# Key sums and numerators of linear attention: one product of 128 stationary columns, or a pair of 64 on the two halves of a bank's partitions

## The chip, the cores and the metric

The kernel runs on one core of one Trainium2 chip. The metric is the device time of one execution in microseconds (us); lower is better. TensorE is called PE, its weight loads PEld, VectorE DVE, ScalarE ACT, GpSimd POOL and SyncE SP.

## The reference

Three stages follow one another. Only the first is touched: linear attention over 4 batches, 8 heads, 576 positions and 64 dimensions per head.

```python
def phi(x):                       # 64 dimensions -> 128 projections -> 256 features
    proj = np.einsum('bhsd,df->bhsf', x, w_phi)
    proj = proj - np.max(np.abs(proj), axis=-1, keepdims=True)
    return np.concatenate([np.exp(proj), np.exp(-proj)], axis=-1)
q_p, k_p = (phi(q), phi(k))
kv = np.einsum('bhsf,bhsd->bhfd', k_p, v)          # key sums, 256 x 64 a head
z = np.sum(k_p, axis=2)
num = np.einsum('bhsf,bhfd->bhsd', q_p, kv)        # numerators
den = np.einsum('bhsf,bhf->bhs', q_p, z)[..., None] + 1e-06
return (num / den)
```

The result, 2304 rows of 512, goes through a gated dense block (512 to 1536 and back, with RMS norm) and then through a router that sends each row to one of 8 expert networks. All values are float32.

## The kernel before

Everything runs in one program: attention, then the dense block in six blocks of 384 rows, then the experts in steps of 128 rows.

Attention takes the batches one after another. The first and the last are written out, the two in between are a loop on each engine. The 576 positions of a batch are cut into four tiles of 128 and a last one, `TAIL`, of 64; the last tile holds two heads side by side on the partitions, so that it has half as many pairs of heads. A batch has ten units: five tiles of keys (`u` from 0 to 4), then five tiles of queries. Each unit goes through this pipeline, in which the steps of several units interleave:

- `transpose_raw` (PE, line 319) turns two heads at a time into `psT`; ACT copies the high part (line 454), DVE the rest (line 529).
- `project` (PE, line 333) makes the projections in `psP` by three products each, of fp32 values in reduced form (fp32r).
- DVE takes the largest magnitude (line 537) and subtracts it (line 558) into `phi`; ACT takes both exponentials (lines 462, 464).
- For a key tile, `sum_kv` adds the tile's part of the key sums. `phi` is the stationary operand (128 positions by 128 features), and `v_one`, 64 values and a column of ones per head, is the moving one, 65 columns. The output is 128 partitions (features) by 65. The sums of 8 heads and 2 halves of features `c` lie in three banks, `psKV`; `kv_at` says where. A full tile has 16 such products (line 368), in plain fp32. The last tile has two heads stacked on its partitions; for three of its pairs of heads one product of 130 moving columns serves both heads (line 355, 6 products), for the fourth there are 4 products of 65 (line 360). `start` is set only on the first product of a bank in a batch.
- After the last key tile DVE and ACT copy the three banks into `kvf` (lines 570, 468).
- For a query tile, `transpose_phi` (PE, line 386) turns `phi` into the `psKV` banks, ACT copies it into `phiT` (line 476), and `numerators` (line 404) multiplies: `phiT` is stationary (128 features by the tile's positions), 65 columns of `kvf` are moving, and two products, one per half of the features, add into `psX`. A full tile has 16 such products; the last tile has 16 with only 64 stationary columns, all of which write partitions 0 to 63.
- DVE divides (lines 576, 578, 585) and SP stores the rows.

On PE the order of a batch is fixed in `batch`: for each unit `u`, first `project` of unit u + 2, then `sum_kv` of this unit (or `transpose_phi` and `numerators`), with `transpose_raw` of unit u + 4 between. PE's order is what sets the sequence of everything around the change; the semaphores `kv_done`, `num_done` and `qt_done` tell DVE and ACT how far it is.

Of the kernel before, what the change touches and what calls it, by code (L numbers as in the profile page):

```python
# [20 lines left out]
def attention_moe_program(nc, q, k, v, w_phi, w_gate, w_val, w_out, rms_g,  # L21
# [3 lines left out]
    FEAT = w_phi.shape[1]  # L25
# [3 lines left out]
    P = 128  # L29
    DV = D + 1  # L30
# [13 lines left out]
    HH = H // 2  # L44
# [6 lines left out]
    HALVES = 2  # L51
# [9 lines left out]
    with top:  # L61
        def sb(ctx, name, shape, dt=F32):
            return ctx.enter_context(nc.sbuf_tensor(name, shape, dt))

        def ps(ctx, name):
            return ctx.enter_context(nc.psum_tensor(name, [P, 512], F32))
# [35 lines left out]
        with mctx:  # L102
# [31 lines left out]
            with actx:  # L134
                k_nat = sb(actx, "k_nat", [P, NJ, H, D])
                q_nat = sb(actx, "q_nat", [P, NJ, H, D])
                v_one = sb(actx, "v_one", [P, NJ, H, DV])
# [6 lines left out]
                phi = sb(actx, "phi", [P, 2, H, 2, FEAT])  # L144
                phiT = sb(actx, "phiT", [P, H, 2, P])
                kvf = sb(actx, "kvf", [P, H * 2 * DV])
# [7 lines left out]
                psKV = [ps(actx, f"psKV{i}") for i in range(3)]  # L154
                psX = actx.enter_context(nc.psum_tensor("psX", [P, 2, 512], F32))
# [27 lines left out]
                BANK_HEADS = 3  # L183
                BANK = BANK_HEADS * 2 * DV


                def kv_at(h, c):
                    if h % HH < BANK_HEADS:
                        return h % HH, (c * HALVES + h // HH) * DV
                    return h // HH, (2 * HALVES + c) * DV  # L190
# [7 lines left out]
                def arrivals(j, b):  # L198
                    return (b + 1) * (16 * HALVES if j == TAIL else 16)

                v_tail = v_one[:, TAIL].rearrange("p (g a) d -> p g a d", a=HALVES)

                def first_batch(b):
                    return isinstance(b, int) and b == 0
# [105 lines left out]
                def attention_tensor(pe, transpose_x):  # L310
# [28 lines left out]
                    def sum_kv(b, j):  # L339
                        pe.wait_ge(exp_done, (b * NU + j + 1) * 2)  # L340
                        pe.wait_ge(v_in[j], arrivals(j, b))
                        if first_batch(b):
                            if j == 0:
                                pe.wait_ge(ones_set, 1)
                        elif j == 0:

                            pe.wait_ge(qt_evac, b * NQT)
                        if j == TAIL:

                            for g in range(HH):  # L350
                                for c in range(2):
                                    feats = phi[:, j % 2, g, c, :]
                                    if g < BANK_HEADS:
                                        bank, at = kv_at(g, c)
                                        mm = nc.tensor.matmul(psKV[bank][:, at:at + HALVES * DV], feats, v_tail[:, g].rearrange("p a d -> p (a d)"),
                                                              start=False, stop=True, skip_group_check=True)
                                        continue
                                    for a in range(HALVES):
                                        bank, at = kv_at(a * HH + g, c)
                                        mm = nc.tensor.matmul(psKV[bank][:, at:at + DV], feats, v_tail[:, g, a, :],  # L360
                                                              start=False, stop=True, skip_group_check=True)
                                if g % 2:
                                    mm.then_inc(kv_done, 1)
                            return
                        for h in range(H):
                            for c in range(2):
                                bank, at = kv_at(h, c)
                                mm = nc.tensor.matmul(psKV[bank][:, at:at + DV], phi[:, j % 2, h, c, :], v_one[:, j, h, :],  # L368
                                                      start=(j == 0 and h < BANK_HEADS and c == 0), stop=False,
                                                      skip_group_check=True)  # L370
                            if h % HH == HH - 1:
                                mm.then_inc(kv_done, 1)

# [15 lines left out]
                    def numerators(b, j):  # L389
                        n = tiles[j][1]  # L390
                        if not (first_batch(b) and j == 0):

                            pe.wait_ge(x_done, b * NJ + j)
                        if j == 0:
                            pe.wait_ge(kv_dve, b * 2 + 2)
                            pe.wait_ge(kv_act, b + 1)
                        for h in range(H):
                            slot, first = (h % HH, h // HH * n) if j == TAIL else (h, 0)
                            if h % 2 == 0:
                                pe.wait_ge(qt_evac, b * NQT + j * NG + slot // 2 + 1)  # L400
                            at = h % HH * DV
                            for c in range(2):
                                bank, kept = kv_at(h, c)
                                mm = nc.tensor.matmul(psX[:n, h // HH, at:at + DV], phiT[:, slot, c, first:first + n],  # L404
                                                      kvf[:, bank * BANK + kept:bank * BANK + kept + DV], start=(c == 0), stop=(c == 1))
                        mm.then_inc(num_done, 1)

                    def batch(b, following):
                        def later(step, u):
                            if u < NU:  # L410
                                step(b, u)
                            elif following is not None:
                                step(following, u - NU)

                        for u in range(NU):
                            j = u % NJ
                            later(project, u + 2)
                            if u < NJ:
                                sum_kv(b, j)
                                later(transpose_raw, u + 4)  # L420
                                continue
                            for g in range(pairs(u) - 1):
                                transpose_phi(b, j, g)
                            later(transpose_raw, u + 4)
                            transpose_phi(b, j, pairs(u) - 1)
                            if following is None and u == NU - 1:

                                pe.wait_ge(t_rest, B * NU)
                                pe.wait_ge(sub_done, B * NU * 2)
                                pe.wait_ge(qt_evac, (B - 1) * NQT + TAIL * NG)  # L430
                                for k in range(KT):
                                    transpose_x(0, k)
                            numerators(b, j)
# [197 lines left out]
            g = Shared()  # L631
# [1114 lines left out]
```

## Time and profile before

| | us |
|---|---|
| median of 3 runs | 989.12 |
| lowest, highest | 986.48, 991.32 |
| the profiled execution | 991.8 |
| its span in the trace | 990.1 |

The rows come from the profiled execution. Busy times of an engine are the time in which it had at least one instruction under way. Matmuls overlap in the pipeline, and so do loads, so the mean duration of one is longer than the distance from one start to the next. A timeline row merges neighbouring instructions of one group: it gives the first start, the time from the first start to the last end, and how many there are. The last one's start is therefore the first start plus that time less the duration of one.

In the forms, `128*64` stands for the size of the stationary operand (rows by columns) and `128x65` for the moving one.

### The profile page before, as it was taken

The numbers are of one execution on the slowest core, as the hardware profiler recorded it, in microseconds if no ns is written. First come the engines' busy times: TensorE is split into PE (matmuls) and PEld (weight loads), VectorE is DVE, ScalarE is ACT, GpSimd is POOL, SyncE is SP. The second block draws the span as 40 slices with busy tenths as digits, with TensorE's granted clock in tenths as the row PEclk, the third lists the DMA queues.
The fourth block names the chain that finished last, engine by engine and source line by source line (L and its number), as shares of the span: only waits on it lengthen the run. The fifth ranks groups of instructions, "written<-read, shape, count | busy, mean of one in ns | idle before, by whom it ended". The sixth has DMA issues, their size and how long they took to land. (4 is left out here: it accounts for less than half of the span.)

```text
span 990.1 us, 18365 instructions
## 1 busy us (share of the span) xinstructions
PE 962.6 (97%) x5812; PEld 881.8 (89%) x5813; DVE 484.8 (49%) x1165; ACT 362.0 (37%) x575; POOL 124.4 (13%) x168
## 2 busy tenths in 40 slices
PE   5999999999999999999999999999999999999994
PEld 5999999999999999999999999999978888888883
DVE  4565665556434374274274364464465444445421
ACT  3464655546423313313213312312252333335320
POOL 6860000000000001001001000000213112112110
PEclk8999999999999999999999999999989999999998
DMA  9852324210321002002002001000332513453310
GB/s 222 206 150 67 84 73 98 74 43 23 113 85 55 22 1 65 0 0 64 0 0 64 0 0 64 1 1 33 113 134 63 193 39 127 148 182 130 119 46 20
DMA packets 87067, 72.27 MB, mean 73 GB/s; under 512 B 66012, under 2 KB 66272, under 8 KB 87017
## 3 DMA queue, kind: packets, MB, share of 16 engines
q1 hardware_dynamic: 81800, 54.79, 19.6%
q0 software_dynamic: 5216, 16.84, 5.3%
q8 instruction: 28, 0.46, 0.2%
q14 instruction: 23, 0.18, 0.1%
HBM read 126.52 MB, written 14.82 MB: 143 GB/s over the span
## 5 line engine op out<-in xcount | busy, mean ns | idle before, releaser
L1286 ACT ACTIVATE silu<-psG 128x384 f32<-128x384 f32 x72 | 35.4, 492 | 259.5 <-PE psV L1066 259.5
L1433 DVE TENSOR_TENSOR hid<-psV,silu 128x384 f32<-128x384 f32 x72 | 40.1, 557 | 175.4 <-ACT silu L1286 175.4
L1066 PE MATMUL psG<-xT_hi,first_chunks 128*128 128x384 f32 x576 | 124.8, 338 | 0.1
L1066 PEld LDWEIGHTS psG<-xT_hi,first_chunks 128*128 128x128 f32 x576 | 103.0, 188 | 5.0 <-issue 0.2
L1066 PE MATMUL psV<-xT_hi,last_chunks 128*128 128x384 f32 x432 | 98.8, 337 | 0.0
L1082 PE MATMUL psO<-wo_hi,hT_hi 128*128 128x512 f32 x216 | 85.3, 395 | 0.0
L1082 PE MATMUL psO<-wo_hi,hT_lo 128*128 128x512 f32 x216 | 85.3, 395 | 0.0
L1082 PE MATMUL psO<-wo_lo,hT_hi 128*128 128x512 f32 x216 | 84.7, 392 | 0.0
L1066 PEld LDWEIGHTS psV<-xT_hi,last_chunks 128*128 128x128 f32 x432 | 77.9, 188 | 0.0
L980 POOL DMA_INDIRECT token_list<-token_i,slot_i x18 | 17.5, 975 | 436.2 <-DVE slot_i L1485 432.5
L558 DVE TENSOR_TENSOR phi<-psP,mx 128x512 f32<-128x512 f32 (+1 forms) x80 | 49.4, 635 | 39.7 <-PE psKV L368 29.8
L404 PE MATMUL psX<-kvf,phiT 128*128 128x65 f32 (+1 forms) x640 | 67.9, 264 | 0.2
L404 PEld LDWEIGHTS psX<-kvf,phiT 128*128 128x128 f32 (+1 forms) x640 | 66.4, 181 | 1.3 <-ACT phiT L476 0.9
L1435 DVE TENSOR_TENSOR hT_lo<-hid,hT_hi 128x384 fp32r<-128x384 f32 x72 | 40.3, 559 | 51.4 <-ACT hT_hi L1293 51.4
L368 PE MATMUL psKV<-v_one,phi 128*128 128x65 f32 x512 | 62.1, 282 | 0.0
L368 PEld LDWEIGHTS psKV<-v_one,phi 128*128 128x128 f32 x512 | 61.8, 201 | 0.0
L1066 PE MATMUL psG<-xT_lo,first_chunks 128*128 128x384 f32 x288 | 61.7, 335 | 0.0
L1293 ACT CAST hT_hi<-hid 128x384 fp32r<-128x384 f32 x72 | 36.8, 512 | 50.2 <-DVE hid L1433 43.2
L476 ACT COPY phiT<-psKV 128x512 f32<-128x512 f32 x72 | 38.2, 593 | 39.0 <-PE psKV L386 38.3
L1066 PEld LDWEIGHTS psG<-xT_lo,first_chunks 128*128 128x128 f32 x288 | 51.3, 188 | 0.0
L1395 ACT CAST h_hi<-psO 128x512 fp32r<-128x512 f32 x40 | 21.5, 591 | 80.5 <-PE psO L1201 80.5
L333 PE MATMUL psP<-w_hi,featT_hi 128*128 128x256 f32 x144 | 46.0, 319 | 3.3 <-DVE phi L558 3.3
(240 smaller groups left out, 1897.0 us busy)
## 6 DMA issues: line engine op xcount, KB each, us to landing
raw_weights<-in_moe_w_dram SPq DMA_DIRECT2D x42, 2048.0 KB
routed_rows<-x SPq DMA_DIRECT2D x6, 774.0 KB, 4.4
row_tile<-attn_rows SPq DMA_DIRECT2D x6, 768.0 KB, 5.6
k_nat<-in_k_dram SPq DMA_DIRECT2D x16, 256.0 KB, 3.3
v_one<-in_v_dram SPq DMA_DIRECT2D x16, 256.0 KB, 4.0
q_nat<-in_q_dram SPq DMA_DIRECT2D x16, 256.0 KB, 3.2
attn_rows<-x_out SPq DMA_DIRECT2D x16, 256.0 KB, 2.2
stage<-in_moe_w_gate_dram POOLq DMA_DIRECT2D x8, 384.0 KB, 4.9
```

Source lines behind the costliest of these rows:

```text
L333: mm = nc.tensor.matmul(psP[bank][:, place * 256:place * 256 + 256], x[:, u % 2, hp, :], w[:, :, :].rearrange("p a f -> p (a f)"), start=( ...
L368: mm = nc.tensor.matmul(psKV[bank][:, at:at + DV], phi[:, j % 2, h, c, :], v_one[:, j, h, :], start=(j == 0 and h < BANK_HEADS and c == 0) ...
L404: mm = nc.tensor.matmul(psX[:n, h // HH, at:at + DV], phiT[:, slot, c, first:first + n], kvf[:, bank * BANK + kept:bank * BANK + kept + DV ...
L476: nc.scalar.copy(phiT[:, 2 * g:2 * g + 2, :, :].rearrange("p h c s -> p (h c s)"), bank[:, :]).then_inc(qt_evac, 1)
L558: nc.vector.tensor_tensor(phi[:, u % 2, n * hb:n * hb + n, 0, :], psP[hb][:, 0:n * FEAT].rearrange("p (h f) -> p h f", h=n), mx[:, u % 2, ...
L1066: mm = nc.tensor.matmul(bank[:, 0:BLK], w[k][:, f * P:(f + 1) * P], x[:, k, :], start=(n == 0), stop=(n == PARTS * KT - 1))
L1082: mm = nc.tensor.matmul(psO[t][:, :], h[:, f % 2, t * P:(t + 1) * P], w[:, f, :], start=(f == 0 and n == 0), stop=(f == NF - 1 and n == PA ...
L1286: nc.scalar.activation(silu[:, f % 2, :], psG[f % 2][:, 0:BLK], ACT.Silu).then_inc(silu_done, 1)
L1293: nc.scalar.copy(hT_hi[:, f % 2, :], hid[:, f % 2, :]).then_inc(hid_hi, 1)
L1395: nc.scalar.copy(h_hi[:, n * 4:(n + 1) * 4, :].rearrange("p k t -> p (k t)"), psHT[n][:, :]).then_inc(ht_hi, 1)
L1433: nc.vector.tensor_tensor(hid[:, f % 2, :], psV[f % 2][:, 0:BLK], silu[:, f % 2, :], ALU.mult).then_inc(hid_done, 1)
L1435: nc.vector.tensor_tensor(hT_lo[:, f % 2, :], hid[:, f % 2, :], hT_hi[:, f % 2, :].bitcast(F32), ALU.subtract).then_inc(hid_lo, 1)
```

## The change

A helper cuts the stationary columns into slices of 64, and each product on lines 355, 360, 368 and 404 becomes one product per slice. The slice of the stationary columns and that of the output's partitions are the same: the first half writes partitions 0 to 63 of the bank, the second 64 to 127. The moving operand of both is what it was. The two products of a pair follow each other in PE's order. In the numerators of the last tile there are 64 columns, so one slice. Flags stay: where a product had `start`, both of its halves have it.

```diff
+                def column_halves(width):
+                    return [slice(at, at + P // 2) for at in range(0, width, P // 2)]
...
-                                    feats = phi[:, j % 2, g, c, :]
                                     if g < BANK_HEADS:
                                         bank, at = kv_at(g, c)
-                                        mm = nc.tensor.matmul(psKV[bank][:, at:at + HALVES * DV], feats, v_tail[:, g].rearrange("p a d -> p (a d)"),
-                                                              start=False, stop=True, skip_group_check=True)
+                                        for part in column_halves(FEAT):
+                                            mm = nc.tensor.matmul(psKV[bank][part, at:at + HALVES * DV], phi[:, j % 2, g, c, part],
+                                                                  v_tail[:, g].rearrange("p a d -> p (a d)"),
+                                                                  start=False, stop=True, skip_group_check=True)
...
-                                        mm = nc.tensor.matmul(psKV[bank][:, at:at + DV], feats, v_tail[:, g, a, :],
-                                                              start=False, stop=True, skip_group_check=True)
+                                        for part in column_halves(FEAT):
+                                            mm = nc.tensor.matmul(psKV[bank][part, at:at + DV], phi[:, j % 2, g, c, part], v_tail[:, g, a, :],
+                                                                  start=False, stop=True, skip_group_check=True)
...
-                                mm = nc.tensor.matmul(psKV[bank][:, at:at + DV], phi[:, j % 2, h, c, :], v_one[:, j, h, :],
-                                                      start=(j == 0 and h < BANK_HEADS and c == 0), stop=False,
-                                                      skip_group_check=True)
+                                for part in column_halves(FEAT):
+                                    mm = nc.tensor.matmul(psKV[bank][part, at:at + DV], phi[:, j % 2, h, c, part], v_one[:, j, h, :],
+                                                          start=(j == 0 and h < BANK_HEADS and c == 0), stop=False,
+                                                          skip_group_check=True)
...
-                                mm = nc.tensor.matmul(psX[:n, h // HH, at:at + DV], phiT[:, slot, c, first:first + n],
-                                                      kvf[:, bank * BANK + kept:bank * BANK + kept + DV], start=(c == 0), stop=(c == 1))
+                                for part in column_halves(n):
+                                    mm = nc.tensor.matmul(psX[part, h // HH, at:at + DV], phiT[:, slot, c, first + part.start:first + part.stop],
+                                                          kvf[:, bank * BANK + kept:bank * BANK + kept + DV], start=(c == 0), stop=(c == 1))
```

## Rows read from the trace of the kernel before

**Rows 1.** The page: busy time and share of the span by engine.

```profile
span 990.1 us, 18365 instructions
...
PE 962.6 (97%) x5812; PEld 881.8 (89%) x5813; DVE 484.8 (49%) x1165; ACT 362.0 (37%) x575; POOL 124.4 (13%) x168
```

**Rows 2.** Busy times by stretch: the batches, then the rest; columns in the first line.

```profile
core 0: us, PE busy (x) PEld busy (x) DVE busy (x) ACT busy (x) POOL busy (x), PEclk, DMA share, GB/s
20.00:83.50 63.50, 63.00 (x527) 62.03 (x527) 35.53 (x68) 34.63 (x51) 40.72 (x43) 0.92 0.69 165
83.50:142.45 58.95, 58.51 (x526) 57.41 (x526) 35.48 (x68) 33.62 (x49) 0.00 (x0) 1.00 0.34 82
142.45:201.40 58.95, 58.51 (x526) 57.41 (x525) 35.59 (x68) 33.63 (x49) 0.00 (x0) 1.00 0.34 80
...
256.00:990.00 734.00, 719.37 (x3704) 644.10 (x3704) 335.57 (x872) 222.32 (x370) 71.07 (x103) 0.99 0.19 63
```

**Rows 3.** Waits in the second batch: us in total, times, longest.

```profile
ACT phiT L476 <- PE psKV L386: 10.0, 5, 3.2
DVE den L576 <- PE psX L404: 7.6, 5, 2.1
DVE phi L558 <- PE psKV L368: 6.5, 7, 1.1
...
PEld psP L333 <- DVE phi L558: 0.8, 2, 0.6
...
PEld psX L404 <- ACT phiT L476: 0.4, 2, 0.2
```

**Rows 4.** Groups by form, attention part: count, then busy us and mean ns.

```profile
L368 PE MATMUL psKV<-v_one,phi 128*128 128x65 f32 x512 | 62.1, 282 | 0.0
...
L404 PE MATMUL psX<-kvf,phiT 128*128 128x65 f32 x512 | 58.9, 273 | 0.0
...
L404 PE MATMUL psX<-kvf,phiT 128*64 128x65 f32 x128 | 9.0, 224 | 0.2
L404 PEld LDWEIGHTS psX<-kvf,phiT 128*64 128x64 f32 x128 | 8.0, 137 | 1.3 <-ACT phiT L476 0.9 <-issue 0.3
```

**Rows 5.** Timeline of PE: a full key sum, full numerators and their neighbours.

```profile
83.56 3.68 PE L368 MATMUL psKV<-v_one,phi 128*128 128x65 f32 x32
87.08 0.39 PE L319 MATMUL psT<-ident,k_nat 128*128 128x128 f32 x2
...
110.94 0.66 PE L386 MATMUL psKV<-ident,phi 128*128 128x128 f32 x4
111.43 3.68 PE L404 MATMUL psX<-kvf,phiT 128*128 128x65 f32 x32
114.92 0.37 PE L333 MATMUL psP<-w_hi,featT_hi 128*128 128x256 f32 x1
```

**Rows 6.** Timeline: last tile's key sums on PE; loads with 24 moving columns.

```profile
104.56 1.50 PE L355 MATMUL psKV<-v_one,phi 128*128 128x130 f32 x12
105.90 1.00 PE L360 MATMUL psKV<-v_one,phi 128*128 128x65 f32 x8
106.74 0.39 PE L319 MATMUL psT<-ident,q_nat 128*128 128x128 f32 x2
...
381.41 0.30 PEld L1108 LDWEIGHTS psM<-small,ones 128*128 128x128 f32 x2
381.63 0.30 PEld L1066 LDWEIGHTS psG<-xT_hi,first_chunks 128*128 128x128 f32 x2
```

**Rows 7.** Timelines: last tile's numerators, 64 stationary columns, in three batches.

```profile
80.48 1.61 PE L404 MATMUL psX<-kvf,phiT 128*64 128x65 f32 x24
82.02 0.39 PE L333 MATMUL psP<-w_hi,featT_hi 128*128 128x256 f32 x1
...
138.14 0.60 PE L386 MATMUL psKV<-ident,phi 128*128 128x128 f32 x4
138.67 2.36 PE L404 MATMUL psX<-kvf,phiT 128*64 128x65 f32 x32
...
253.34 0.49 PE L1049 MATMUL psG<-ident,row_tile 128*128 128x128 f32 x3
253.76 2.08 PE L404 MATMUL psX<-kvf,phiT 128*64 128x65 f32 x32
...
253.76 1.94 PEld L404 LDWEIGHTS psX<-kvf,phiT 128*64 128x64 f32 x32 [0.17 <-issue]
```

**Rows 8.** Busy times in units of the second batch, keys and queries (columns as rows 2).

```profile
99.10:104.50 5.40, 5.40 (x50) 5.40 (x50) 3.28 (x6) 1.76 (x4) 0.00 (x0) 1.00 0.46 97
...
111.40:118.60 7.20, 7.20 (x66) 7.20 (x65) 4.16 (x9) 4.69 (x8) 0.00 (x0) 1.00 0.30 80
118.60:125.00 6.40, 6.40 (x60) 6.40 (x59) 3.77 (x9) 4.59 (x8) 0.00 (x0) 1.00 0.23 61
```

## Prediction

> **What bounds the kernel now.** I read the page first: TensorE (PE) is busy for 97% of the span, VectorE for 49%, ScalarE for 37% [rows 1]. Then I asked for busy times by stretch. The attention part runs to about 256 us as four batches, of which the second and third take 58.95 us each, with PE busy for 58.51 us of it and the weight loads (PEld) for 57.41 us, at a granted clock of 1.00, the upper of its two levels [rows 2]. The list of waits in one batch says the same from the other side: ScalarE and VectorE wait for PE for 10 us and more in total, while PE and PEld wait for others for some 2 us [rows 3]. So in attention a nanosecond more or less on PE is a nanosecond of the span, until another engine is in the way. After 256 us nothing is edited.
>
> The groups by form show what the edit meets [rows 4]. Lines 368 and 404 have 512 full-size records each, but the four batches hold only 256 products of each kind (4 batches, 4 full tiles, 8 heads, 2 halves of the features): each fp32 product is two pairs of a load and a matmul. The form 128*64 on line 404 is of special use: the numerators of the half-size last tile already run with 64 stationary columns and 65 moving ones, always on partitions 0 to 63.
>
> How long does one pair take? Not what the "mean ns" says (273 to 282), since pairs overlap; the starts tell. The timeline has 32 records of full numerators start at 111.43 us and the next group at 114.92: 3.49 us, or 0.11 a pair [rows 5]. What sets 0.11? With only 24 moving columns two loads still take from 381.41 to 381.63, 0.11 each, and with 130 moving columns 12 pairs go from 104.56 to 105.90, 0.11 each too [rows 6]. So with 65 columns it is the load of 128 stationary columns that sets the pace, and the stream of 65 columns, half of the 130-column one, needs about 0.055 and lies beside it. With 64 stationary columns the last tile's pieces give the slope: 32 records span 2.08 us and 24 records 1.61 us, so (2.08 - 1.61) / 8 = 0.0585 us a pair [rows 7]. Load and stream are then about equal, and neither can hide more of the other.
>
> **The change, part by part.** Every product of 128 stationary columns becomes two of 64. The loads cover the same columns in all, but the 65 moving columns are streamed twice. Last tile's numerators have 64 columns already and stay as they are. No DMA, semaphore or wait is added; each increment stays on the last matmul.
>
> (1) Pace, if the halves go one after the other. 64 records at 0.0585 in place of 32 at 0.11.
>
> (2) Change of form. Before a group of 64 columns there is a longer pause. For the full numerators the last transpose starts at 110.94 + 0.66 - 0.27 = 111.33 and the first product at 111.43: 0.10 [rows 5]. For the 64-column ones it is 138.14 + 0.60 - 0.27 = 138.47 to 138.67: 0.20; in the last batch 253.34 + 0.49 - 0.27 = 253.56 to 253.76, again 0.20 although nothing is waited for there but an issue gap [rows 7]. So the entry costs 0.10 more. The first pair and the exit cost about 0.05 each more (they are inside the sums below, since I take whole groups). That is 0.2 for each stretch of 64-column work. There are 36 new stretches: 20 key sums and 16 full numerators.
>
> In the Trainium skill, "TensorEngine Tiling (Array Packing)", Key Properties, says that changing the tiling mode drains TensorE; the trace agrees, with the 0.10 us above.
>
> (3) A full group, put together from rows: 24 records of 64 columns take from 80.48 to 82.02, 1.54 us including first pair and exit [rows 7]; 64 records take 1.54 + 40 x 0.0585 = 3.88. Against 3.49 that is +0.39, and with the entry +0.49 us. There are 16 full key sums, which take the same now (83.56 to 87.08, 3.52 [rows 5]), and 16 full numerators: 32 x 0.49 = +15.7 us.
>
> (4) Last tile of the key sums, 4 times. Three heads' pairs use 130 moving columns. There the stream sets the pace (0.11), so halving the stationary columns saves nothing and doubles the number: 12 pairs, 1.34 us, become 24, 2.66 us, if they run in turn; if the halves run side by side it is 1.34 again. The trace has no such case; the bounds are 0 and +1.32, and I take the upper one, because the same assumption is in (1). The 8 pairs of 65 columns after them take 106.74 - 105.90 = 0.84 and become 16 x 0.0585 = 0.94: +0.10. With 0.2 for the form: +1.6 each, +6.5 us for the four.
>
> Together +22.2 us. What covers any of it? PE's idle time in a batch is 0.44 us [rows 2], part of which is a wait for VectorE's shift that a slower PE would shorten: I take off 1 us. The sum is **+21 us**. On the profiled execution's 991.8 us that makes 1012.8; the runs' median is 989.1, which I take as base: **1010 us**. VectorE and ScalarE only get more slack.
>
> **The rivals.** (A) is the forecast: halves in turn, 1010 us. It rests on one reading of the trace: loads don't run ahead. In a group of 64-column pairs the last load starts at 253.76 + 1.94 - 0.14 = 255.56 us and the last matmul at 253.76 + 2.08 - 0.22 = 255.62 [rows 4, 7]: after 32 pairs the loads lead by one, as they did at the start. All these were on one column half, though, so the trace cannot say what happens when the next pair goes to the other.
>
> (B) Halves side by side; ends on the other side. The array's columns 0 to 63 and 64 to 127 load and stream at once, each at 0.0585 a pair. The kernel's order (both pairs of one half, then both of the other) lets a half's second pair run with the other half's first. Then 64 records take as long as 32 of the last tile: 1.54 + 8 x 0.0585 = 2.01, with the entry 2.21 against 3.49 + 0.10 = 3.59, so -1.38 for each of 32 groups, -44 us; the last tile's sums gain 0.4 on the short products and lose 0.2 on the form, -0.7 us for four. Not all would reach the span. By units [rows 8], a key unit would shrink from 5.4 to about 4.0 us, where VectorE needs up to 3.3 us; a query unit from 7.2 or 6.4 to about 5.8 or 5.0, where ScalarE needs up to 4.7 us. That is near enough for stalls, so I count four fifths: -36 us, 953 us; all of it would be 944. It decides as soon as the load of one half can start before the second matmul of the other. For it: the loads are the bound now, and the array's other half is idle meanwhile. Against it: the order puts the second pair of one half ahead of the first pair of the other, and the loads seen never pass a matmul that waits.
>
> "TensorEngine Tiling (Array Packing)" in the Trainium skill, Theoretical Speedup, puts 64 stationary columns at up to 2x, and Key Properties says that different tiles can load and multiply in parallel: that is this rival, and no row of this trace shows or refutes it. The Trainium skill's "TensorE: Matmul & The Clock Gate", The mechanism, speaks against it: a load would overlap with matmuls in flight only where the row group differs, and here both halves use all rows. The trace already departs from that sentence (loads of the same rows lie beside the matmul before), so I let neither page decide.
>
> (C) Streams side by side, loads in turn. Then the loads set the pace, and four loads of 64 columns at half of 0.11 are as long as two of 128: no change of pace, the 130-column sums gain nothing and lose nothing, and what stays is the change of form: 36 x 0.2 = +7 us, 997 us. This is what is left if the halves are independent and there is one path for weights.
>
> (D) Every change of half costs like a change of form. Each product has two; 552 products (512 full ones and 40 of the last tile's sums) x 2 changes x 0.05 us (the first pair's extra) = +55 us on top of (A), about 1065 us. No row shows a change of half, so it can't be excluded, only called unlikely: the rows show the drain where the form changes, not the place.
>
> (E) The 64-column form may not be used at position 64 as it is at 0, so that a half costs a full load, 0.11: +55 us or more as well. It goes with (D).
>
> **How the numbers follow.** (A) 0.48, (B) 0.31, (C) 0.12, (D) and (E) 0.06, nothing measurable (a partial gain that just pays for the drains) 0.03. What a measurement can tell from no change here is about 0.5%, 5 us. Faster by more: (B) and a little, 0.32. Within: 0.05. Slower by more: (A), (C), (D), 0.63. The likeliest case's own range is 1003 to 1016 (lower: the 130-column sums partly side by side and PE's gaps as cover; upper: a full drain's cost on exit from the key sums too). Since (B) holds 3 in 10, the range for 8 in 10 must reach to its lower end: 942 to 1018.
>
> **What the changed profile would show.** If (A): lines 368 and 404 have twice the records, all as 128*64, a full group's 64 records span 3.8 to 3.9 us, batches two and three take some 64.3 us instead of 58.95, PE stays at 99% there, and the drain before each group shows as 0.20 us. If (B): a group of 64 spans about 2 us, neighbouring starts of the two halves nearly coincide, a batch takes 46 to 50 us, and new waits of PE for VectorE's shift and ScalarE's copy appear. If (C): 3.5 us a group. If (D): pauses of some 0.05 at every second pair. In all cases the dense and expert parts, from the end of attention on, take the same 734 us. The forecast is wrong if loads to the other half start early; that one thing carries it.

## The result and the profile after

The changed kernel takes 950.24 us (median of 4 runs, 950.06 to 950.70) against 987.8 us for the kernel before in the same job (985.57 to 991.32). The ratio is 0.9614, with a 95% interval of 0.9582 to 0.9646: 37.6 us less. The forecast was 1010 us, in the other direction. The time lies inside the stated range of 942 to 1018 us only because rival (B), halves side by side, with 953 us, was taken into it; the likeliest case's own range, 1003 to 1016, is missed.

The page of the changed kernel, lines that answer to [rows 1], and its instruction queue:

```profile
span 948.3 us, 20573 instructions
...
PE 914.5 (96%) x6916; PEld 827.0 (87%) x6917; DVE 484.6 (51%) x1165; ACT 361.6 (38%) x575; POOL 124.9 (13%) x168
...
q8 instruction: 44, 0.72, 0.4%
```

PE has 1104 more matmuls than before (552 products with two records each, as the change says), and yet 48 us less of busy time. The timeline of PE, a full key sum, the last tile's sums and a full numerators group, answers to [rows 5, 6]:

```profile
74.01 2.09 PE L374 MATMUL psKV<-v_one,phi 128*64 128x65 f32 x64
76.03 0.66 PE L322 MATMUL psT<-ident,q_nat 128*128 128x128 f32 x4
...
85.50 1.55 PE L358 MATMUL psKV<-v_one,phi 128*64 128x130 f32 x24
86.89 0.64 PE L365 MATMUL psKV<-v_one,phi 128*64 128x65 f32 x16
87.45 0.66 PE L322 MATMUL psT<-ident,q_nat 128*128 128x128 f32 x4
...
102.55 0.60 PE L392 MATMUL psKV<-ident,phi 128*128 128x128 f32 x4
103.08 2.08 PE L411 MATMUL psX<-kvf,phiT 128*64 128x65 f32 x64
105.10 0.39 PE L336 MATMUL psP<-w_hi,featT_hi 128*128 128x256 f32 x1
```

64 records of 64 columns span 2.08 us, to the hundredth what 32 records took where they all lay on one half [rows 7]. The 24 records of 130 moving columns take 1.39 us to the next group, where 12 took 1.34. The first 20 ns of a key sum show the pairing directly; these are the loads in a window of that length (74.00 to 74.02 us):

```profile
74.01 0.14 PEld L374 LDWEIGHTS psKV<-v_one,phi 128*64 128x64 f32 x2
```

Two loads have started within 0.01 us and end within 0.14 us of the first start, which is what a single one takes [rows 4]. So both halves load at once; where all products lie on one half, only one load starts there (experiment 1). Before the numerators the pause of the changed form is there as read before: the last transpose starts at 102.55 + 0.60 - 0.27 = 102.88, the first product at 103.08, 0.20 us.

Now busy times by stretch, columns as in [rows 2]: a batch of the loop, the next as far as 174 us, and the rest.

```profile
70.20:124.67 54.47, 48.73 (x801) 45.52 (x800) 35.79 (x68) 33.54 (x49) 0.00 (x0) 0.96 0.38 92
124.67:174.00 49.33, 49.03 (x827) 46.16 (x828) 36.12 (x68) 33.55 (x49) 0.00 (x0) 0.98 0.40 95
217.60:940.00 722.40, 716.15 (x3704) 641.68 (x3704) 335.54 (x872) 221.96 (x370) 71.39 (x103) 1.00 0.19 63
```

The first of them lasts 54.47 us, but PE is busy for only 48.73. Where the difference lies the list of waits of that stretch says, and then PE's timeline at its end:

```profile
ACT featT_hi L461 <- PE psT L322: 7.8, 5, 2.9
DVE mx L544 <- PE psP L336: 6.0, 1, 6.0
PEld psP L336 <- issue: 5.8, 2, 3.0
...
PE psP L336 <- issue: 5.4, 2, 2.8
...
PEld psP L336 <- DVE phi L565: 0.4, 1, 0.4
...
PE psP L336 <- DVE phi L565: 0.2, 1, 0.2
```

```profile
113.85 2.36 PE L411 MATMUL psX<-kvf,phiT 128*64 128x65 f32 x32
118.82 0.38 PE L336 MATMUL psP<-w_hi,featT_hi 128*128 128x256 f32 x1 [2.61 <-issue]
122.03 0.58 PE L336 MATMUL psP<-w_lo,featT_hi 128*128 128x256 f32 x1 [2.83 <-issue]
122.40 0.42 PE L336 MATMUL psP<-w_hi,featT_lo 128*128 128x256 f32 x1
```

These are two pauses that no semaphore explains, exactly where PE's program turns from the first middle batch to the second. In the kernel before, the same group starts at 138.67 us [rows 7] and the projections follow 2.29 us later, with no wait between:

```profile
140.96 0.39 PE L333 MATMUL psP<-w_hi,featT_hi 128*128 128x256 f32 x1
```

The granted clock falls during the second pause, as further stretches show:

```profile
118.80:122.00 3.20, 0.38 (x1) 0.19 (x1) 0.00 (x0) 0.00 (x0) 0.00 (x0) 0.69 0.20 46
122.00:124.60 2.60, 2.57 (x11) 2.42 (x11) 0.69 (x1) 0.00 (x0) 0.00 (x0) 0.50 0.02 6
124.60:129.40 4.80, 4.80 (x79) 4.59 (x78) 2.85 (x5) 1.18 (x2) 0.00 (x0) 0.77 0.04 9
129.40:134.00 4.60, 4.60 (x113) 4.27 (x112) 3.38 (x7) 2.94 (x5) 0.00 (x0) 1.00 0.75 161
```

After almost 6 us in which it ran only a few matmuls, PE works at a granted share of 0.50, 1.2 GHz, and is back at 2.4 GHz by 129.4. So two questions were open: is it the place on the array that lets the halves overlap, and how near must they be; and what are the pauses.

### The profile page after: what moved, and what is told of

Its sections match the earlier page's. It is cut to its first block and busy times, and to the rows that moved or that the text cites. A ratio compares the mean times of both kernels' runs of the same rounds, so it can differ in the third digit from the quotient of the medians.

```text
span 948.3 us, 20573 instructions
## 1 busy us (share of the span) xinstructions
PE 914.5 (96%) x6916; PEld 827.0 (87%) x6917; DVE 484.6 (51%) x1165; ACT 361.6 (38%) x575; POOL 124.9 (13%) x168
## 5 line engine op out<-in xcount | busy, mean ns | idle before, releaser
L544 DVE TENSOR_REDUCE mx<-psP 128x4 f32<-128x512 f32 (+1 forms) x80 | 47.4, 628 | 8.3 <-PE psP L336 8.3
L1089 PEld LDWEIGHTS psO<-wo_hi,hT_lo 128*128 128x128 f32 x216 | 40.5, 188 | 8.8
L1682 DVE TENSOR_SCALAR y<-psO,gate_now 128x512 f32<-128x512 f32 x20 | 15.0, 749 | 62.6 <-PE psO L1221 61.3
L1089 PEld LDWEIGHTS psO<-wo_lo,hT_hi 128*128 128x128 f32 x216 | 40.6, 188 | 6.6
L1089 PEld LDWEIGHTS psO<-wo_hi,hT_hi 128*128 128x128 f32 x216 | 40.6, 188 | 6.3
```

The costliest lines, as they stand in the source:

```text
L544: nc.vector.tensor_reduce(mx[:, u % 2, n * hb:n * hb + n], psP[hb][:, 0:n * FEAT].rearrange("p (h f) -> p h f", h=n), AX.X, ALU.max, apply ...
L1089: mm = nc.tensor.matmul(psO[t][:, :], h[:, f % 2, t * P:(t + 1) * P], w[:, f, :], start=(f == 0 and n == 0), stop=(f == NF - 1 and n == PA ...
```

## The experiments

All times stand beside runs of the kernel before on the same chip (medians 988.7 to 990.6).

**1. One half of the array only.** In the key sums of tiles 1 to 4 both halves write partitions 0 to 63, so the sums and the results are wrong; the instructions are as many and as large.

```diff
+                def placed(part, j):
+                    return part if j == 0 else slice(0, part.stop - part.start)
...
-  nc.tensor.matmul(psKV[bank][part, at:at + DV], ...
+  nc.tensor.matmul(psKV[bank][placed(part, j), at:at + DV], ...
```

> The changed kernel, but in the key sums of tiles 1 to 4 both 64-column products write partitions 0 to 63 (so half of the sums of these tiles is added in the wrong place; the instructions are as many and as large). This is the case my forecast assumed, halves in turn. If only the place makes the difference, a full group of 64 records takes 3.88 us as put together from rows before, +1.86 on each of 12, and the last tile's 130-column pairs 24 x 0.11 = 2.66 in place of 1.39, its 65-column ones 0.94 in place of 0.56: +1.65 on each of 4. That is +29 us, about 979 us. Rival (64-column products overlap wherever they lie): 950 us.

Measured: 994.91 us, ratio 1.0058 (1.0033 to 1.0083). The timeline of its sums, and its first product of the dense part:

```profile
81.05 3.95 PE L377 MATMUL psKV<-v_one,phi 128*64 128x65 f32 x64
84.92 0.65 PE L325 MATMUL psT<-ident,q_nat 128*128 128x128 f32 x4
...
98.11 2.88 PE L361 MATMUL psKV<-v_one,phi 128*64 128x130 f32 x24
100.83 1.10 PE L368 MATMUL psKV<-v_one,phi 128*64 128x65 f32 x16
101.85 0.66 PE L325 MATMUL psT<-ident,q_nat 128*128 128x128 f32 x4
...
247.20 0.94 PE L1076 MATMUL psG<-xT_hi,first_chunks 128*128 128x384 f32 x4
```

The group now spans 3.95 us in place of 2.09, the 130-column pairs take 100.83 - 98.11 = 2.72 us. The start of that group shows a single load in a window from 81.00 to 81.10 us, its first 50 ns, where the changed kernel had two in 20:

```profile
81.05 0.13 PEld L377 LDWEIGHTS psKV<-v_one,phi 128*64 128x64 f32 x1
```

The dense part, whose first product starts at 217.61 us in the changed kernel, starts 247.20 - 217.61 = 29.6 us later, against 29 expected. The time is 15 us worse still, which the expectation missed: the wrong sums route rows to other experts. The program has 8 transposes of expert rows per step (1024 hidden values in tiles of 128), 168 of them here and 160 in the changed kernel, so one expert step more. From the first of these transposes to the last it is 254.4 us here and 240.6 there, 13.8 us; the rest of the 15 us was not followed up. None of it lies in attention.

```profile
L1211 PE MATMUL psO<-ident,expert_hid 128*128 128x128 f32 x168 | 21.7, 272 | 0.0
```

```profile
L1208 PE MATMUL psO<-ident,expert_hid 128*128 128x128 f32 x160 | 20.7, 272 | 0.0
```

So my prices for halves in turn were close and the place decides. Same instructions, same number, same size: on one half in turn, on two halves together. One thing besides the half differs: both products of a pair now add into the same output elements. Experiment 2 speaks against that as the cause, since there neighbouring products of one half write different elements and still go in turn.

**2. Halves further apart in the queue.** In full key sums four heads' first halves come first, then their second halves (16 pairs apart); in full numerators two heads' (8 pairs).

```diff
-                            for c in range(2):
-                                for part in column_halves(n):
+                            for part in column_halves(n):
+                              for h in range(lead, lead + heads):
+                                for c in range(2):
```

> All 64-column products stay, but the two halves of a product no longer follow each other: in full key sums four heads' first halves (16 pairs) come ahead of their second halves, in full numerators two heads' (8 pairs). If the array only overlaps a half with what stands near it in the queue, runs of one half go at one pair per 0.0585 us: a key sum spans about 3.7 to 3.9 us, as my forecast had it, and the time comes out above before, up to 1005 us. Rival (the queue looks 64 instructions ahead): with 8 pairs (16 instructions) the overlap stays whole, with 16 pairs too, and the time is 950 us.

Measured: 982.09 us, ratio 0.9918 (0.9891 to 0.9946).

```profile
93.27 3.41 PE L376 MATMUL psKV<-v_one,phi 128*64 128x65 f32 x64
...
105.29 2.70 PE L416 MATMUL psX<-kvf,phiT 128*64 128x65 f32 x64
```

3.41 us with 16 pairs apart, 2.70 with 8. Fully in turn is 3.95 (read from the key sums alone) and fully side by side 2.09. The 0.54 us gained at 16 pairs fall on 3 changes of half, 0.18 us each, or three pairs of 0.0585; at 8 pairs there are 7 changes for 1.25 us, again 0.18 each. So PE starts a half's work about three pairs ahead of its turn and no more. Neither side of the expectation was met: groups of 3.7 to 3.9 us and a time above the kernel before's were too slow, as the overlap at each change was left out, and the rival with a reach of 64 instructions was too fast.

**3. One head's halves apart** (4 pairs), the same edit with one head at a time.

> Between the changed kernel's order and the one with halves far apart: both products of one head in the first half (4 pairs), then both in the second. If the look ahead is only an instruction or a few, groups span between 2.1 and 3.8 us, about 3 us (one overlap at each change of half); if it reaches over 8 instructions, 2.1 us and 950 us.

Measured: 953.53 us, ratio 0.9625 (0.9577 to 0.9673), near the changed kernel's.

```profile
97.53 2.14 PE L416 MATMUL psX<-kvf,phiT 128*64 128x65 f32 x64
```

With a reach of three, 4 pairs apart still overlap nearly whole: 2.14 us, one pair's time more than 2.09.

**4. Key sums alone, and 5. numerators alone.** Line 411 or lines 358 to 374 keep one product of all columns.

```diff
-                                for part in column_halves(n):
+                                for part in [slice(0, n)]:
```

> Only the key sums are in halves, the numerators are whole again. Side by side: a full key sum of 64 records spans 2.09 us as in the changed kernel, against 3.68 before, so 16 groups save 16 x 1.4 = 22 us and the time is about 966 us. A batch has 148 more pairs of load and matmul than before, 128 fewer than with both parts. If the two pauses of 2.6 and 2.8 us at the loop's turn come from the length of the loop's program, they should be absent or fewer here. Rival (the pauses come from DMA traffic, not from length): they stay, and the time is near 972 us.

> Only the numerators are in halves, the key sums are whole again. Side by side: full numerators of 64 records span 2.09 us against 3.68, 16 groups save 22 us, about 966 us. With the pauses bound to the program's length none is expected at the loop's turn; then the two savings, here and with the sums alone, add up to about 44 us, more than the 37.6 us of both together. Rival (pauses from traffic): they stay, and the savings add up to what both give.

Measured: sums alone 963.57 us, ratio 0.9752 (0.9720 to 0.9784); numerators alone 967.43 us, ratio 0.9780 (0.9746 to 0.9814). Against 989.26 us these are -25.7 and -21.8, together -47.5, where both parts in the changed kernel gave -37.6. So the changed kernel loses some 10 us that neither part loses alone. Neither has a pause at the turn; PE's projections (`psP`), where the changed kernel's pauses lie, wait for issue 0.5 us at the longest with the sums and 0.6 with the numerators. From 20 to 260 us, sums alone, then numerators alone:

```profile
PEld psP L336 <- issue: 1.0, 2, 0.5
```

```profile
PEld psX L411 <- issue: 3.0, 18, 0.2
...
PEld psP L336 <- issue: 1.3, 2, 0.6
```

The 18 short waits at the numerators (`psX`), 0.17 us on average, are the change of form ahead of the groups of halves; with whole numerators there are 2.

**6. The loop written out.**

```diff
-                    with pe.Fori(1, B - 1) as b:
+                    for b in range(1, B - 1):
                         batch(b, b + 1)
```

> The changed kernel, with TensorE's loop over the two middle batches written out, so that its program has no jump back there. If the pauses of 2.61 and 2.83 us at the turn come from fetching instructions again after a jump, they vanish, and so does the stretch at the lower clock behind them: 950.2 - 5.4 - about 3 = 942 us. Rival (fetches are slowed by the load traffic wherever they fall): pauses stay or move, 950 us.

Measured: 942.98 us, ratio 0.9544 (0.9512 to 0.9575). This is the fastest kernel of the study, 7.3 us below the changed one (the two ratios' intervals lie apart), and its dense part starts at 208.54 us, 9.1 us earlier. That is more than the 5.4 us of the two pauses; the lower clock behind them has its part in the rest. The second middle batch and PE's timeline at the former turn:

```profile
116.58:164.14 47.56, 47.20 (x802) 44.41 (x801) 35.54 (x68) 33.55 (x49) 0.00 (x0) 1.00 0.43 102
```

```profile
112.71 2.32 PE L411 MATMUL psX<-kvf,phiT 128*64 128x65 f32 x32
114.96 0.39 PE L336 MATMUL psP<-w_hi,featT_hi 128*128 128x256 f32 x1
```

A batch takes 47.56 us, 11.4 less than before, and the turn 2.25 us from one group to the next in place of 4.97 and a second pause.

**7. The same in the kernel before.**

> The kernel before, with the same loop written out. Its trace has no pause at the turn (0.15 us), so both theories expect the same time as before, within 1 us. If writing the loop out is itself worth something, it shows here and must be taken off from the run of the changed kernel without the loop.

Measured: 989.57 us, ratio 1.0004 (0.9982 to 1.0026). Writing the loop out is worth nothing by itself.

**8. Four heads whole.** In full key sums heads 0 to 3 keep one product of 128 columns, with the loop kept.

```diff
-                                for part in column_halves(FEAT):
+                                for part in column_halves(FEAT) if h >= HH else [slice(0, FEAT)]:
```

> The changed kernel with the loop, in which the full key sums of the first four heads are whole again: a batch of TensorE's program has 64 pairs fewer than the changed kernel's and 64 more than with the numerators' or 84 more than with the sums' halves alone. Without pauses the time would be that of the halves without the loop, 943, plus 16 x 0.8 for the whole heads, about 956 us. With the two pauses and the lower clock behind them it is about 964 us. Either outcome puts the length at which the pauses begin between two kernels; if the pauses depended on DMA traffic and not on length, they should come and go here regardless of it.

Measured: 954.21 us, ratio 0.9647 (0.9595 to 0.9699), and no pause at the turn. By the counts of a batch, matmuls and loads together, the changed kernel has 802 + 801 = 1603 in its loop and pauses; this one, with 64 pairs fewer, has some 1475 and doesn't, like the sums alone with about 1350. So the pauses belong to a loop whose program is long, over a point between 1475 and 1603, and they need the jump, since the same program written out has none.

The rate at which PE uses its program is another suspect for these pauses. The runs of experiments 1 and 2 rule it out: they have as many matmuls and loads in the loop as the changed kernel, need 55.9 and 56.5 us from a batch's first key sum to the turn where the changed kernel needs 48.6, and pause at the same place. One half only, then halves apart:

```profile
133.12 0.38 PE L339 MATMUL psP<-w_hi,featT_hi 128*128 128x256 f32 x1 [2.52 <-issue]
```

```profile
134.49 0.38 PE L336 MATMUL psP<-w_hi,featT_hi 128*128 128x256 f32 x1 [2.65 <-issue]
```

Their second pauses are 3.19 and 2.96 us. Nor is it the kernel's own transfers: all these kernels make the same transfers in attention, and from 118.8 to 122.0 us the changed kernel's DMA engines are busy for 0.20 of the time.

The fetches of instructions during attention, the packets of queue 8 from 20 us to the end of attention, go the same way. In order, the kernel before, the changed kernel, four heads whole, and halves with the loop written out:

```profile
q8 instruction: 13, 0.21, 0.4%
```

```profile
q8 instruction: 28, 0.46, 1.0%
```

```profile
q8 instruction: 18, 0.29, 0.6%
```

```profile
q8 instruction: 25, 0.41, 0.9%
```

The changed kernel has 10 packets more than four heads whole, for a program that is only 3 x 128 = 384 matmuls and loads longer, and more even than the version without a loop. So it seems to fetch again what it had, though no row says which instructions a packet carries. That the pauses are such fetches is the reading that fits all of this; what the runs show is that they need the jump and the length.

The Trainium skill, "Runtime: NRT & Kernel Launch", Instruction fetch mechanics, gives TensorE a store of 2048 instructions, refilled in blocks of 256, and says that a taken branch whose target isn't in the current window of two pages waits for a fetch. The runs agree in kind. They don't agree with a window of two such blocks, 512 instructions as an estimate from that section's figures: the kernel before has 526 + 526 = 1052 matmuls and loads in its loop and turns without a pause.

**9. Quarters.** Products of 32 stationary columns, loop written out.

```diff
-                    return [slice(at, at + P // 2) for at in range(0, width, P // 2)]
+                    return [slice(at, at + P // 4) for at in range(0, width, P // 4)]
```

> Products of 32 stationary columns, four to each old one (the last tile's numerators two), loop written out. The load of 32 columns should take half of that of 64, the stream of 65 moving columns stays at about 0.055 us. If the stream sets the pace of a pair now and the quarters run four abreast, a full group takes as long as with halves, 2.1 us, and the time is that of halves without the loop, 942 us. If the loads set it, the group shrinks towards 1.1 us and the time to some 920 us. If issuing sets a floor (128 records in 1.9 us is one pair per 15 ns), the group takes longer than 2.1 us.

Measured: 970.1 us, ratio 0.9776 (0.9722 to 0.9831). Three groups of numerators of its timeline:

```profile
106.45 2.01 PE L411 MATMUL psX<-kvf,phiT 128*32 128x65 f32 x122
110.00 0.32 PE L411 MATMUL psX<-kvf,phiT 128*32 128x65 f32 x6 [1.54 <-issue]
...
114.06 1.46 PE L411 MATMUL psX<-kvf,phiT 128*32 128x65 f32 x88
117.30 0.78 PE L411 MATMUL psX<-kvf,phiT 128*32 128x65 f32 x40 [1.79 <-issue]
...
121.10 2.03 PE L411 MATMUL psX<-kvf,phiT 128*32 128x65 f32 x128
```

An undisturbed group takes 2.03 us, as with halves, though each load has half as many columns. That fits four quarters abreast with the stream of 65 columns setting the pace; a limit on how fast pairs can be issued could give the same figure and isn't excluded. The group came out as expected for that case, the time of 942 us did not. Of the 27 us above the halves without the loop, 22.2 lie in 18 waits of PE for issue during attention, 14.1 of them at the numerators and key sums, often in the middle of a group. I read them as PE using up its program faster than it is fetched; 128 loads and 128 matmuls in 2 us is twice the rate of the halves. No run here tests that.

## Why the prediction was wrong, step by step

- **What bounds the kernel** held. PE was the bound in attention, and its savings reached the time. VectorE and ScalarE, at 35.5 and 33.6 us of 47.56 a batch, did not get in the way, but for one wait of 1.7 us at the end of attention, where PE needs rows from VectorE (`psM`, with and without the loop).
- **The reading that loads set the pace of 128-column pairs** held, and is why the change pays: two loads of 64 columns at once are half of one of 128. The 130-column sums, which their stream paces, gained nothing (1.39 us against 1.34).
- **(1), pace "if the halves go one after the other"**, is the step that failed, and (3) and (4) with it: a full group was put at 3.88 us and took 2.02 to the next start. The sign that the prediction named, loads to the other half starting early, is there in the two loads at 74.01 us. I took "loads don't run ahead", read from pairs that all lay on one half, for a rule of the queue; it is a rule of one half of the array. A row from one half cannot tell a queue in strict order from a place that is still taken, and I never asked which of the two it showed. Across halves PE looks about three pairs ahead (experiments 2 and 3), and the kernel's order, two pairs to a half, is inside that. The price itself was right: on one half a group takes 84.92 - 81.05 = 3.87 us to the next start, against 3.88 in the sum. (Two slips in the working change nothing: (2.08 - 1.61) / 8 is 0.0588, not 0.0585, and 989.1 + 7.2 for rival (C) is 996.)
- **(2), the change of form**, held at the entry: 0.20 us ahead of the numerators read above, and 18 such waits with the numerators alone. The Trainium skill says in "TensorEngine Tiling (Array Packing)", Key Properties, that a change of mode drains TensorE; the 0.20 us agree with it again.
- **(4)** gave 0 and +1.32 us as bounds for the 130-column sums and took the upper; they measured 1.39 against 1.34 us, the lower.
- **Rival (B)** named what happened, and its 2.01 us a group measured 2.02 to the next start. It foresaw the loss of a fifth in waits for VectorE and ScalarE. That loss did not come: in the batch PE waits for VectorE for 0.2 us and its loads for 0.4. A loss of about the same size came from elsewhere, the pauses at the loop's turn and the clock behind them, 7.3 us by the run without the loop. So 953 us was near the measured 950 by luck, for a wrong reason; without pauses (B)'s undiminished 944 us meets the measured 943.
- **Rivals (C), (D) and (E)** are out: loads run together, a change of half costs nothing that a group's time shows, and position 64 is as good as 0.
- **The two rules** that I set against each other: in the Trainium skill, "TensorEngine Tiling (Array Packing)", Key Properties, says that different tiles can load and multiply in parallel, which is borne out by two loads within 0.01 us; the group's factor is 3.95 / 2.09 = 1.9. The sentence of the Trainium skill's "TensorE: Matmul & The Clock Gate", The mechanism, by which a load overlaps with matmuls in flight only where the row group differs, doesn't hold here: both halves use all rows. I had noted that the trace already departed from that sentence, and still weighed it equally; I should have discounted it.

## What to carry to other kernels

Where small fp32 products with 65 or so moving columns are bound by the load of their stationary columns, try cutting those columns into two halves on different partitions of the output, and change halves in the queue at least every four load-and-matmul pairs: 64 pairs took 2.09 us with 2 at a time, 2.14 with 4, 2.70 with 8 and 3.41 with 16. Judge a resource that the trace shows in one place only (one half of the array) by both ends, and don't let "it never overlapped here" stand for "it can't". After lengthening a loop on TensorE, look at its turn for waits put down to issue: a longer program can give part of the gain back. Here writing the loop out recovered it, 7.3 us.

## What the runs showed that I had not expected

Two things. A loop body of 1603 matmuls and loads costs 2.61 and 2.83 us of pauses at its turn, while 1475 cost none. And a program may be too dense: in quarters, pauses of 1.54 and 1.79 us appear within groups even without a jump, as if 128 pairs in 2.03 us outran the fetches.
